# Loads of the first tile, rounding of the first weights, and joined attention products in a fused attention and two-FFN kernel

## The edit

Five things are changed. (1) The first tile's q, k and v get buffers of their own where needed, and their loads are issued by SP, ACT and POOL. (2) The high part of `w1` is rounded by ACT and the low part made by DVE, in program order of the first tile; POOL only loads. (3) ACT squares too, and rounds in a third operation; DVE only subtracts. (4) The value products of a unit go behind the same place as the score products of the next unit, in the other half of the same two banks. (5) The last tile is stored by SP in four DMAs instead of eight from POOL. The first tile's row leaves the loop.

```diff
-    FIRST, PERIOD = 2, 6
-    TURN_QK, SCORE, TURN_PROBS, WEIGH = 0, 2, 3, 6
+    FIRST, PERIOD = 0, 6
+    TURN_QK, SCORE, WEIGH, NORMALIZE, TURN_PROBS = range(5)
+    AFTER = {TURN_QK: 0, SCORE: 2, WEIGH: 8, NORMALIZE: 2, TURN_PROBS: 3}
+    W1_FIRST = 3
...
+        scored = ab_all[:, :, 0:HALF]
+        weighed = lambda ahead: acc_all[:, 1:3, 0:HALF] if ahead else ab_all[:, :, HALF:COLS]
+        q_first, k_first, v_first = (place(f"{n}_first", ...) ...)
...
 sync:
+            load_first(sp, 0, False)
+            load_first(sp, 1, False)
+            load_v_first(0)
+            load_first(sp, 2, False)
+            load_v_first(1)
+            load_first(sp, 3, False)
+            load_v_first(2)
+            load_v_first(3)
...
+            for s in range(SUBS):
+                sp.wait_ge(o_dve if s % 2 else o_act, 2 * (TILES - 1) + s // 2 + 3)
+                sp.dma_start(out_tile[PAIRS - 1, 1][P * s:P * s + P], y_out[:, s, :]).then_inc(last_stored, 16)
 gpsimd:
-            def cut_w1(i):
-                pool.wait_ge(w1_loaded[i], 16)
-                cut(w1[i // 2], w1_raw[i // 2], slice(i % 2, i % 2 + 1), w1_hi, w1_lo, i + 1)
+            load_first(pool, 2, True)
+            load_first(pool, 3, True)
+            pool.wait_ge(q_loaded_first[1], QK_UNIT // 2)
             load_w1(0)
...
+            for i in range(W1_FIRST, 2 * G1):
+                pool.wait_ge(w1_loaded[i - 2], 16)
+                load_w1(i)
+            pool.wait_ge(w1_lo, 2 * G1)
 scalar:
             def relu_square(t, f):
...
+                nc.scalar.activation(tmp1[:, :], tmp0[:, :], ACT.Square).then_inc(h_sq, 1)
+                act.wait_ge(h_sq, F1 * t + f + 2)
                 act.wait_ge(y_step, F1 * t + f + 1)
-                nc.scalar.activation(hid1[:, f % RING1, 0, :], tmp0[:, :], ACT.Square).then_inc(h_hi, 1)
+                nc.scalar.activation(hid1[:, f % RING1, 0, :], tmp1[:, :], ACT.Copy).then_inc(h_hi, 1)
+            def round_w1(i):
+                act.wait_ge(w1_loaded[i], 16)
+                nc.scalar.activation(w1[i // 2][:, i % 2, 0, :], w1_raw[i // 2][:, i % 2, 1, :], ACT.Copy).then_inc(w1_hi, 1)
...
+            load_first(act, 0, True)
+            load_first(act, 1, True)
 vector:
+            def cut_w1(i):
+                dve.wait_ge(w1_hi, i + 1)
+                nc.vector.tensor_tensor(w1[i // 2][:, i % 2, 1, :], w1_raw[i // 2][:, i % 2, 1, :],
+                                        f32(w1[i // 2][:, i % 2, 0, :]), ALU.subtract).then_inc(w1_lo, 1)
...
-            def square_cut(t, f):
-                dve.wait_ge(h_relu, F1 * t + f + 3)
-                dve.wait_ge(h_lo, F1 * t + f + 1)
-                nc.vector.tensor_tensor(tmp1[:, :], tmp0[:, :], tmp0[:, :], ALU.mult).then_inc(h_sq, 1)
-                dve.wait_ge(h_sq, F1 * t + f + 2)
+            def cut_hidden(t, f):
                 dve.wait_ge(h_hi, F1 * t + f + 2)
...
             def tile1(t, p, more, first=False):
                 for place, (kind, f) in enumerate(ROW):
                     if kind == "H" and (f < F1 or more):
                         cut_hidden(t, f)
                     for c, part in behind(place) if more else []:
...
+                    if first and kind == "O" and f + W1_FIRST < 2 * G1:
+                        cut_w1(f + W1_FIRST)
```

More of the change, by code:

```diff
@@ L72, in chunk_attention_two_ffn @@
     BUILD_AT = 2
+    W1_FIRST = 3
     ROW = [(kind, f + lag) for f in range(F1) for kind, lag in (("H", LAG), ("O", 0))]
-    FIRST, PERIOD = 2, 6
-    TURN_QK, SCORE, TURN_PROBS, WEIGH = 0, 2, 3, 6
+    FIRST, PERIOD = 0, 6
+    TURN_QK, SCORE, WEIGH, NORMALIZE, TURN_PROBS = range(5)
+    AFTER = {TURN_QK: 0, SCORE: 2, WEIGH: 8, NORMALIZE: 2, TURN_PROBS: 3}
     def behind(place):
-        return [(c, part) for c in range(UNITS) for part in (TURN_QK, SCORE, TURN_PROBS, WEIGH)
-                if FIRST + PERIOD * c + part == place]
+        return [(c, part) for part in (TURN_QK, SCORE, WEIGH, NORMALIZE, TURN_PROBS) for c in range(UNITS)
+                if FIRST + PERIOD * c + AFTER[part] == place]
     assert B == GROUPS and 2 * D == P and 2 * CHUNK == P and S == COLS + CHUNK
@@ L118, in chunk_attention_two_ffn @@
         x = place("x", [P, 2, 2, DC, COLS], F32R, at)
+        at_x1 = at + 2 * DC * KB
         y_raw = [place(f"y_raw{p}", [P, DC, COLS], F32, at + 2 * DC * KB * p) for p in range(2)]
@@ L161, in chunk_attention_two_ffn @@
         kn = place("kn", [P, 2, COLS], F32, at + 2 * KB)
+        q_first, k_first, v_first = (place(f"{n}_first", [P, 2, COLS], F32, at_x1 + 2 * KB * i) for i, n in enumerate("qkv"))
         qt = place("qt", [P, COLS], F32, at + 4 * KB)
@@ L179, in chunk_attention_two_ffn @@
         HALF = COLS // 2
-        two_banks = lambda a: a[:, :, 0:HALF].rearrange("p b (g k) -> p b g k", k=CHUNK)
-        scored = ab_all
-        weighed = lambda ahead: acc_all[:, 1:3, :] if ahead else ab_all[:, :, :]
+        two_banks = lambda a: a.rearrange("p b (g k) -> p b g k", k=CHUNK)
+        scored = ab_all[:, :, 0:HALF]
+        weighed = lambda ahead: acc_all[:, 1:3, 0:HALF] if ahead else ab_all[:, :, HALF:COLS]
         slots = lambda a: a.rearrange("p (b g k) -> p b g k", b=2, k=CHUNK)
@@ L193, in chunk_attention_two_ffn @@
         v_loaded = [sem("v_loaded_even"), sem("v_loaded_odd")]
+        q_loaded_first, k_loaded_first, v_loaded_first = ([sem(f"{a}_loaded_first{c}") for c in range(UNITS)] for a in "qkv")
         qk_turned = sem("qk_turned")
@@ L224, in chunk_attention_two_ffn @@
         o_act, o_dve = sem("o_act"), sem("o_dve")
-        out_stored = sem("out_stored")
+        out_stored, last_stored = sem("out_stored"), sem("last_stored")
         f32 = lambda ap: ap.bitcast(F32)
@@ L232, in chunk_attention_two_ffn, with q_of, k_of, v_of @@
         QK_UNIT, V_UNIT = 32 * 2 * SLICES, 32 * 2
-        loads = lambda unit, n, c: unit // 2 * (n - c % 2) + unit
+        loads = lambda unit, n, c: unit // 2 * (n - UNITS - c % 2) + unit
         OUTS = 16 * 2 * SUBS
+        def q_of(n):
+            return (qn if n < 2 else q_first)[:, n % 2, :]
+        def k_of(n):
+            return (kn if n < 2 else k_first)[:, n % 2, :]
+        def v_of(n):
+            return (vn if n < 2 else v_first)[:, n % 2, :]
+        def load_first(engine, n, keys):
+            dst, src = (k_of(n), k) if keys else (q_of(n), q)
+            for i in range(SLICES):
+                head, features = 2 * n + SQ * i // D, slice(SQ * i % D, SQ * i % D + SQ)
+                engine.dma_start(dst[SQ * i:SQ * i + SQ, :].rearrange("r (g d) -> r g d", d=SQ),
+                                 of_tile(src)[0, 0, head][:, features].rearrange("(g r) d -> r g d", r=SQ)
+                                 ).then_inc((k_loaded_first if keys else q_loaded_first)[n], 32)
         def steps_under(end):
@@ L278, in load_qk @@
             def load_qk(n, place, c):
-                if not isinstance(n, int) or n >= 2:
-                    sp.wait_ge(qk_turned, 2 * (n - 1))
+                sp.wait_ge(qk_turned, 2 * (n - 1))
                 for dst, src in ((qn, q), (kn, k)):
@@ L295, in load_v @@
             def load_v(n, place, c):
-                if not isinstance(n, int) or n >= 2:
-                    sp.wait_ge(attn, n - 1)
+                sp.wait_ge(attn, n - 1)
                 for b, h2 in QUADRANTS:
@@ L314, in serve, with load_v_first @@
                             load(n + c + lead, after, c + lead - UNITS)
[L316 to L319, removed]
+            def load_v_first(n):
+                for b, h2 in QUADRANTS:
+                    sp.dma_start(v_of(n)[half(h2 ^ b), :].rearrange("r (g b d) -> r g b d", b=2, d=D)[:, :, b, :],
+                                 of_tile(v)[0, 0, 2 * n + h2].rearrange("(g b r) d -> b r g d", b=2, r=CHUNK)[b]
+                                 ).then_inc(v_loaded_first[n], 16)
+            load_first(sp, 0, False)
[6 more added lines that the diff above has]
+            load_v_first(3)
+            load_qk(UNITS, (0, 1), 0)
+            load_qk(UNITS + 1, (0, 1), 1)
+            load_v(UNITS, (0, 1), 0)
             with sp.Fori(0, PAIRS - 1) as j:
@@ L352, in _ @@
                 serve_pair(p)
+            for s in range(SUBS):
+                sp.wait_ge(o_dve if s % 2 else o_act, 2 * (TILES - 1) + s // 2 + 3)
+                sp.dma_start(out_tile[PAIRS - 1, 1][P * s:P * s + P], y_out[:, s, :]).then_inc(last_stored, 16)
+            sp.wait_ge(last_stored, 16 * SUBS)
         @block.gpsimd
@@ L379, in _ @@
                                     pattern=[[-1, P]], channel_multiplier=1).then_inc(ready, 1)
-            pool.wait_ge(qk_loaded[0], QK_UNIT)
+            load_first(pool, 2, True)
+            load_first(pool, 3, True)
+            pool.wait_ge(q_loaded_first[1], QK_UNIT // 2)
             load_w1(0)
-            cut_w1(0)
-            pool.wait_ge(qk_loaded[0], 2 * QK_UNIT)
+            pool.wait_ge(q_loaded_first[2], QK_UNIT // 2)
             load_w1(1)
```

(118 more changed lines are left out.)

## The program it belongs to

```python
# q, k, v: (8, 8, 576, 64) f32; chunks of 64 tokens
scores = np.matmul(q_c, k_c.transpose(0, 1, 2, 4, 3)) / 8
attn = exp(scores - max(scores)); attn /= attn.sum(-1, keepdims=True) + 1e-9
x = np.matmul(attn, v_c)                      # -> (4608 tokens, 512)
h = np.maximum(x @ w_in, 0)                   # 512 x 2048
x = h * h @ w_out                             # 2048 x 512
g = x @ w_gate; silu = g / (1 + exp(-g))      # 512 x 1536
out = silu * (x @ w_val) @ w_out2             # 1536 x 512
```

## Baseline

| what | value |
|---|---|
| time, median of 3 (lowest, highest) | 1725.99 us (1725.73, 1726.19) |
| profiled execution: time, span | 1726.4 us, 1724.8 us |
| PE busy | 1688.7 us (98%) |
| DVE, ACT, POOL busy | 987.8, 430.1, 480.2 us |
| last `cut_x` of the first tile ends (chain) | 50.84 us |
| first tile's row of 32 places ends (PE timeline) | 157.1 us |
| ACT, one 128x512 activation | Relu 0.60 us, Square 0.63, Exp 0.63 |
| DVE, one 128x512 operation, at 95 to 150 us | 0.69 us; from 52 to 90 us up to 2.79 us |
| POOL, one part of `w1` | 1.05 us to round, 2.3 to 2.7 us to subtract |
| last evacuation ends, last DMA data, span ends | 1713.4, 1717, 1724.8 us |

### One profiled run, no edit

How to read it: one execution, slowest core, us unless ns; L and a number is a source line. 1 busy time by engine, 2 the same in 40 slices (tenths; PEclk the granted TensorE clock), 3 DMA queues, 4 the chain that set the end, 5 groups by cost and what they waited for, 6 DMA issues and landing times.

```text
span 1724.8 us, 27275 instructions
## 1 busy us (share of the span) xinstructions
PE 1688.7 (98%) x9576; PEld 1381.0 (80%) x9576; DVE 987.8 (57%) x1514; ACT 430.1 (25%) x696; POOL 480.2 (28%) x718
## 2 busy tenths in 40 slices
PE   6899999999999999999999999999999999999997
PEld 5678888888888888888888888888888888888885
DVE  4874757666575657465434355565556555565551
ACT  1222222222222222222222222132113221232221
POOL 5977667677676400000400000000000000000001
PEclk8899999999999999999999999999999999999999
DMA  7534534344443412120515555526553565436521
GB/s 169 149 87 115 121 105 99 98 123 107 113 114 106 92 49 40 44 44 25 196 31 147 179 171 156 146 76 190 171 154 97 166 174 150 123 88 182 145 59 41
DMA packets 267565, 200.15 MB, mean 116 GB/s; under 512 B 202656, under 2 KB 202656, under 8 KB 265376
## 3 DMA queue, kind: packets, MB, share of 16 engines
q1 hardware_dynamic: 248672, 132.18, 30.4%
q0 software_dynamic: 17600, 57.69, 10.3%
q10 hardware_dynamic: 1152, 8.39, 1.2%
HBM read 155.19 MB, written 42.99 MB: 115 GB/s over the span
## 4 chain that ended last, share of the span: by engine, by line
PE 95%; DVE 2%; SPq 1%; DMA 1%; issue 0%; ACT 0%; POOL 0%; DVEq 0%; ACTq 0%
PE acc L483 40%; PE hb L483 37%; PE ab L483 15%; PE ab L525 1%; SPq L286 1%; PE ab L501 1%; DVE tmp L945 1%; DMA kn<-in_k 1%; DVE tmp L923 0%; DVE hid L948 0%; POOL out L451 0%; PE acc L512 0%; DVE total L919 0%; DVE pt L934 0%; DVE qt L897 0%
## 5 line engine op out<-in xcount | busy, mean ns | idle before, releaser
L483 PE MATMUL acc<-hid,w 128*128 128x512 f32 x1728 | 427.0, 396 | 1.8 <-DVE hid L948 1.8
L483 PE MATMUL hb<-x,w 128*128 128x512 f32 x1728 | 419.4, 391 | 3.7 <-DVE kt L897 2.8
L483 PEld LDWEIGHTS hb<-x,w 128*128 128x128 f32 x1728 | 324.2, 188 | 73.4 <-DVE kt L897 3.6
L483 PEld LDWEIGHTS acc<-hid,w 128*128 128x128 f32 x1728 | 321.6, 189 | 71.9 <-issue 2.2
L483 PE MATMUL acc<-w,hid 128*128 128x512 f32 x1296 | 303.6, 389 | 0.0
L483 PEld LDWEIGHTS acc<-w,hid 128*128 128x128 f32 x1296 | 243.3, 188 | 50.5
L945 DVE TENSOR_TENSOR tmp<-tmp 128x512 f32<-128x512 f32 x144 | 118.5, 823 | 286.4 <-ACT tmp L745 264.9
L483 PE MATMUL hb<-xc,w_slot 128*128 128x512 f32 x1008 | 246.2, 389 | 0.1
L483 PE MATMUL ab<-xc,w_slot 128*128 128x512 f32 x1008 | 246.0, 389 | 0.0
L483 PEld LDWEIGHTS hb<-xc,w_slot 128*128 128x128 f32 x1008 | 189.1, 188 | 39.9 <-issue 0.7
L483 PEld LDWEIGHTS ab<-xc,w_slot 128*128 128x128 f32 x1008 | 189.2, 188 | 39.2
(11 more groups left out here) (103 smaller groups left out, 1397.9 us busy)
## 6 DMA issues: line engine op xcount, KB each, us to landing
w_slot<-sums SPq DMA_DIRECT2D x384, 256.0 KB, 2.9
sums<-cut_out POOLq DMA_DIRECT2D x96, 256.0 KB, 3.0
vn<-in_v SPq DMA_DIRECT2D x144, 64.0 KB, 2.5
out<-y_out POOLq DMA_DIRECT2D x72, 128.0 KB, 2.8
qn<-in_q SPq DMA_DIRECT2D x128, 64.0 KB
kn<-in_k SPq DMA_DIRECT2D x128, 64.0 KB
mid<-y_raw ACTq DMA_DIRECT2D x8, 1024.0 KB, 4.1
b_raw<-mid POOLq DMA_DIRECT2D x4, 2048.0 KB, 8.8
```

Of the source, the lines that this page charges most:

```text
L483: mm = nc.tensor.matmul(dst, stat[a], mov[b], start=first and i == 0, stop=last and i == 2, skip_group_check=more)
```

## Timing with the edit

Change in run time: +0.76%.

The changed kernel takes 1738.42 us (median of four runs, 1736.28 to 1744.01) against 1726.09 us before: the ratio is 1.0076, 95% interval 1.0062 to 1.0089. It is slower by 12 us. The profiled execution took 1736.28 us, with a span of 1734.7 us, 9.9 us more than the 1724.8 us of before.

A forecast was written before the change was run, and what follows sets the result against it. PE was taken to bound the kernel, never waiting from about 90 us on. Terms -15 - 12 + 28 + 10 - 5 - 2 gave +4 us, raised to +6 for the clock: 1732 us, range 1720 to 1743.

The forecast's parts named there:

- Loads of the first tile: Ahead of the rows, more issuing engines and fewer transfers in front bring x from 50.84 to about 36 us: 15 us gained.
- The row's old losses: In the first tile's row, the losses of before (106 us against 94.5 of pure PE work) go: 12 us gained.
- Waits for w1: In the first tile's row, PE waits nearly 8 us at H4 and H10, 2.5 to 4.5 at four others: 28 us.
- Clock behind the waits: Behind six waits of PE in the first tile's row, the lower clock costs about 10 us more.
- Joined visits: In PE's visits to attention in the later tiles, joining saves 0.23 us in each of 21 visits: 5 us gained.
- nothing else happens in the later rows: From about 90 us on PE never waits, so only first tile, visits to attention and tail can move; no size given.
- Tail: At the kernel's end, the changed stores of the last tile gain 1.5 to 2 us.

## Review

### Why the prediction was right, and where its terms were off

The prediction said slower, 1732 us with a range of 1720 to 1743; measured were 1738.4 us. The main cause is the one that it named: in the first tile's row the low part of each piece of `w1` was put into DVE's program order behind the attention of the same place, and PE needs it one place later. DVE took 11.4 us from the end of one product to the end of that low part (43.9 to 55.3 us), while PE had 3.6 us of work. PE waited 29.4 us in six waits and lost about 12 us more at the lower clock behind them, which more than used up the 17.2 us that the faster start gave (x, the attention's output of the first tile, was complete at 33.6 us instead of 50.8). With the low parts made two parts earlier, and no work taken away, the row fell from 136.8 to 94.7 us and the kernel took 1699.1 us.

That the kernel came out slower does not rest on this cause alone. With these waits left in, but the loops of ACT and DVE over the pairs of tiles written out, it took 1724.5 us beside 1725.3 us for the kernel before. The prediction had nothing for the returns of these loops (+12 us) and undersized the gain at the end (by 6 us). That its time is off by 6 us and no more owes something to luck: two misses of opposite sign half cancelled.

Point by point:

- **Loads of the first tile, -15 us.** x was to be complete at about 36 us instead of 50.8; it was at 33.6 (-17.2). With POOL cutting the weights as before and the rest of the change kept, PE started on it at 37.8 us: 13 us remain with POOL cutting, and 4 us net come from moving that work. In that run DVE took up the last unit's q and k at 22.4 us, without waiting for them, and in the kernel before at 33.9 us, when the keys landed. That names the loads for the 13 us; no run changed the loads alone. The Trainium skill, "SBUF — State Buffer", section "Who interferes with whom", says that a DVE instruction with two SBUF inputs contends with a GpSimd instruction that reads SBUF. The trace of that run agrees: while POOL subtracted (46.77 to 49.13 us), DVE's subtraction took 2.87 us instead of 0.69, and eight one-input transposes that overlapped another of POOL's subtractions took 3.59 us, against 3.58 without it. One input is no safeguard for every operation: a 128x8 TENSOR_SCALAR of DVE beside POOL's subtraction took 2.40 us at 80.95 us, against 0.17.
- **The row's old losses, -12 us.** The first tile's row of before took 106.3 us, and the prediction set 94.5 us of PE work against it. At the pace of 2.72 us for twelve matmuls its 390 large ones and the eight visits of PE to the attention, 0.85 us each, come to 95.2 us, an estimate, so the losses were 11 us. With the waits for `w1` taken out the changed row took 94.7 us at full clock, so this term is shown.
- **Waits for w1, +28 us.** Two waits of nearly 8 us and four of 2.5 to 4.5 us were forecast, at H4 and H10 and at H6, H8, H12 and H14 (H: the products of a hidden block); measured from H4 to H14 were 7.91, 2.35, 4.40, 8.08, 2.34 and 4.34 us, 29.4 in all. Adding up the durations on DVE's queue between the end of H3 and the part that H4 needs gave 11.3 us, and 11.4 were measured.
- **Clock behind the waits, +10 us.** About 12 us: behind three of the four waits of over 4 us the granted clock was 0.50 of full speed, the lower level (1.2 GHz), for the 5.3 us of the next twelve matmuls; behind the fourth it was 0.67, a mean of both levels. The working was weaker than the number: it took one stretch of before that lost 3.0 us, and six times that is 18 us, not 10. Behind the waits of 2.35 and 2.34 us the loss was 0.2 and 1.8 us.
- **Joined visits, -5 us.** Putting a unit's value products behind the same place as the next unit's score products gave 1.0 us for a row, -7 us over seven rows. What a joining saves was taken as the time around a visit's products, 0.23 us; with three joinings in a row it was 0.34 us each.
- **The step that failed: nothing else happens in the later rows.** The prediction read "from about 90 us on PE never waits" as a property that the change keeps. But the change moved the transposes of q and k, the score products and the softmax two places forward, so the transposes stand at the first place of a row instead of the third. ACT stood still for 5.5 us at each return of its loop, and this reached PE: two waits of 3.9 and 4.1 us and some low clock, +12 us. With the loops of ACT and DVE written out the two waits were gone and the kernel took 1724.5 us. The kernel before had no such gap on ACT; it had one on DVE, idle for 7.2 and 7.1 us at its first two returns, 4.5 us of each after its input was ready, and PE did not wait. That the two places of slack hid it, and would have hidden ACT's, is argued from the traces; no run put the attention back.
- **Tail, -1.5 to -2 us.** Measured -8.2 us, of which 1.8 lie ahead of the last data moved, the size that was forecast, and 6.4 behind it. The prediction counted only the issues. With the last tile stored by POOL in eight DMAs again the kernel took 1746.5 us, 8 us more, and the span ended 7.3 us after the last data instead of 0.9.

Against the forecast sum of +4 us, the returns give +12, the tail -6.2 and the other terms together about -1: +9, where the spans differ by 9.9 us. The profiled execution was the fastest of the four, so the median lies 2 us higher still.

### What to carry to other kernels

Work moved to a less busy engine lands at a place in that engine's queue: add up what stands between the last release and the new item, and compare it with what the consumer has left to do; 50% busy says nothing on this. Give such one-time work more lead than its longest neighbours take: here one place of 2.7 us stood against 11.4 us of DVE's chain, and with four places more the waits were gone. When a change takes slack out of a software pipeline, look in the trace of before for gaps that were harmless until then, above all on engines that wait for nothing at a loop's return.

### What the runs showed of the hardware

- A loop's return can cost an engine 5.5 to 5.9 us in which it waits for nothing that the profile shows: 5.5 us on ACT in the changed kernel and 5.9 us with the low parts made earlier. DVE in the kernel before was idle for up to 7.2 us there, at least 4.5 us of it with its input ready. None was seen on ACT at the same return in the kernel whose POOL cuts the weights, where ACT's code ahead of the loop differs. The Trainium skill, "Runtime: NRT & Kernel Launch", section "Instruction fetch mechanics", says that a taken branch to a target outside the engine's current pages stalls until the page is fetched. With the loops written out the waits of PE behind it went, which agrees. So does the DMA view: its queue q14, of kind "instruction", moved two packets (0.02 MB) in each of ACT's two gaps in the changed kernel, and none from 326 to 334 us and from 515 to 519.2 us around the returns where ACT had no gap. Which engine these packets served is not shown, so that the gap is a fetch stays likely, not shown.
- Behind eight last stores by POOL the span ended 7.3 us after the last data, in both kernels that had them, and behind four by SP 0.9 us. What fills this time stays open, and so does whether the engine or the number of stores sets it.
